# The low-weight pass over a 64-row tail, run as two 64-row array tiles side by side

**Profile.** One profiled execution on the slowest core, in us unless ns is written; L12 is line 12 of the kernel. 1 busy time (PEld: TensorE's weight loads), 2 busy tenths in 40 slices (PEclk: granted clock), 3 DMA queues, 4 the chain that ended last, 5 costly groups with the idle time before them and its releaser, 6 DMA issues.

```text
span 1277.0 us, 16553 instructions
## 1 busy us (share of the span) xinstructions
PE 1225.4 (96%) x5312; PEld 981.9 (77%) x5312; DVE 884.2 (69%) x1207; ACT 714.0 (56%) x1264; POOL 743.7 (58%) x546
## 2 busy tenths in 40 slices
PE   0899999999999999999999999999999999999998
PEld 0578787887878878787787878878787787878886
DVE  6858759576695866769577685866869577695442
ACT  2676565655555555565655655555564655656554
POOL 7786555555555555555555555555555555565554
PEclk9999999999999999999999999999999999999999
DMA  5230001000000000000000010000000000000000
GB/s 156 60 113 9 32 13 34 0 16 31 16 31 12 4 31 16 31 12 28 6 16 31 12 34 12 4 31 16 31 12 10 24 16 31 12 0 8 4 1 25
DMA packets 13870, 31.37 MB, mean 25 GB/s; under 512 B 1316, under 2 KB 7586, under 8 KB 13856
## 3 DMA queue, kind: packets, MB, share of 16 engines
q1 hardware_dynamic: 13856, 31.19, 7.5%
HBM read 24.89 MB, written 6.29 MB: 24 GB/s over the span
## 4 chain that ended last, share of the span: by engine, by line
POOL 46%; issue 36%; PE 14%; DVE 2%; POOLq 1%; DMA 1%; ACT 0%; SPq 0%; DVEq 0%
POOL g_lo L788 45%; PE acc_tail L315 1%; PE h L292 1%; PE h L299 1%; PE acc_main L317 1%; PE acc_main L316 1%; PE h L293 1%; PE h L296 1%; PE h L300 1%; PE acc_main L309 1%; PE acc_tail L310 1%; POOLq L787 1%; DVE tap L624 1%; DVE conv L604 1%; DMA x_tile<-in_x 1%
## 5 line engine op out<-in xcount | busy, mean ns | idle before, releaser
L788 POOL TENSOR_TENSOR g_lo<-g_full,g_hi 128x512 fp32r<-128x512 f32 x511 | 698.1, 1367 | 518.9 <-ACT g_hi L422 518.8
L422 ACT ACTIVATE g_hi<-g_full 128x512 fp32r<-128x512 f32 x512 | 322.2, 629 | 129.9 <-DVE g_full L644 119.6
L631 DVE TENSOR_SCALAR pre<-h 128x512 f32<-128x512 f32 x240 | 166.0, 692 | 256.7 <-PE h L300 256.6
L408 ACT ACTIVATE pre<-pre 128x512 f32<-128x512 f32 x240 | 151.9, 633 | 235.2 <-DVE pre L631 234.9
L411 ACT ACTIVATE pre<-h 128x512 f32<-128x512 f32 x256 | 152.0, 594 | 152.8 <-PE h L300 152.5
L644 DVE SCALAR_TENSOR_TENSOR g_full<-pre,h 128x512 f32<-128x512 f32 x256 | 172.8, 679 | 88.0 <-ACT pre L411 88.0
L315 PE MATMUL acc_tail<-g_lo,out_tail 128*128 128x512 f32 x512 | 206.3, 403 | 16.4 <-POOL g_lo L788 14.7
L292 PE MATMUL h<-feed_hi,in_lo 128*128 128x512 f32 x512 | 205.1, 401 | 0.8 <-ACT feed_hi L433 0.8
L299 PE MATMUL h<-feed_tail,in_tail_hi 128*128 128x512 f32 x512 | 202.9, 396 | 0.0
L293 PE MATMUL h<-feed_hi,in_hi 128*128 128x512 f32 x512 | 202.7, 396 | 0.0
L309 PE MATMUL acc_main<-g_hi,out_lo 128*128 128x512 f32 x512 | 202.4, 395 | 0.0
(11 more groups left out here) (69 smaller groups left out, 1097.4 us busy)
## 6 DMA issues: line engine op xcount, KB each, us to landing
x_tile<-in_x SPq DMA_DIRECT2D x14, 960.0 KB
result<-o_tile SPq DMA_DIRECT2D x16, 384.0 KB, 2.3
stage_out<-in_moe_w_out SPq DMA_DIRECT2D x8, 384.0 KB, 4.4
stage_in<-in_moe_w_in SPq DMA_DIRECT2D x8, 256.0 KB, 3.2
stage_tail<-in_moe_w_in SPq DMA_DIRECT2D x16, 128.0 KB, 3.7
gen<-in_weight_gen SPq DMA_DIRECT2D x16, 112.0 KB, 2.0
x_tile<-in_x SPq DMA_DIRECT2D x1, 768.0 KB
x_tile<-in_x SPq DMA_DIRECT2D x2, 283.5 KB
```

The source lines that it names most:

```text
L422: nc.scalar.activation(g_hi[:, f % RING, :], g_full[:, f % RING, :], ACT.Copy).then_inc(hi_ready, 1)
L788: nc.gpsimd.tensor_tensor(g_lo[:, slot, :], g_full[:, slot, :], g_hi[:, slot, :].bitcast(F32), ALU.subtract).then_inc(lo_ready, 1)
```

**Timings so far.**

| | before |
|---|---|
| median of 3 runs | 1279.29 us (1278.55 to 1279.58) |
| span of the profiled execution | 1277.0 us |
| mean granted TensorE clock | 0.999 |
| TensorE matmul busy (PE) | 1225.4 us, 96%, 5312 instructions |
| TensorE weight load busy (PEld) | 981.9 us, 77% |
| VectorE (DVE) | 884.2 us, 69% |
| ScalarE (ACT) | 714.0 us, 56% |
| GpSimd (POOL) | 743.7 us, 58% |
| L300 matmul, the low-weight tail pass | 512 times, mean 395 ns |

**Reference program.**

```python
def _moe_ref(x, w_in, w_out):
    h = x @ w_in                      # (8192, 192) @ (192, 2048)
    g = np.where(h > 0.0, h, 1.0 * (np.exp(np.minimum(h, 0.0)) - 1.0))
    return (g @ w_out).astype(np.float32)

def _moe2_ref(x, w_in, w_out):
    h = x @ w_in
    relu6 = np.clip(h + 3.0, 0.0, 6.0)
    g = h * relu6 / 6.0
    return (g @ w_out).astype(np.float32)

def reference(...):
    x = _attn_ref(...).reshape(8192, 192)
    x = _moe_ref(x, moe_w_in, moe_w_out)
    return _moe2_ref(x, moe2_w_in, moe2_w_out)
```

**Change tried.** In even steps the low-weight tail pass becomes two matmuls of 64 weight rows each, in array rows 0 to 63 and 64 to 127. The first takes the lower 64 rows of in_tail_lo and of feed_tail into this step's h bank. The second takes the upper 64 rows of in_tail_lo, for the next step's weights, and a new tile feed_twin into the next step's h bank, which it starts. The odd steps have no low-weight tail pass of their own, and their first matmul accumulates. feed_twin holds in its rows 64 to 127 a second copy of the tail's high part; ScalarE writes it, one more activation per tile and layer. The product of the tail's two low parts, which the full 128-row pass had with it, is no longer computed. Before the pair TensorE waits for hi_ready of step q - 3, since the next step's bank must be free; that wait stood right behind this place before. y_low and z_low become one buffer, low.

```diff
@@ -112,8 +112,9 @@
         feed_hi = [sb(f"feed_hi{i}", [P, cols], F32R) for i in range(2)]
         feed_lo = [sb(f"feed_lo{i}", [P, cols], F32R) for i in range(2)]
         feed_tail = [sb(f"feed_tail{i}", [P, cols], F32R) for i in range(2)]
+        feed_twin = [sb(f"feed_twin{i}", [P, cols], F32R) for i in range(2)]
         y_raw = sb("y_raw", [P, cols])
-        y_low = sb("y_low", [tail, cols])
+        low = sb("low", [tail, cols])
         y_sum = sb("y_sum", [tail, cols])
 
         pre = sb("pre", [P, RING, cols])
@@ -281,24 +281,36 @@
 
         @block.tensor
         def _(pe):
-            def first_product(f, layer, feed, t):
+            def first_product(q, f, layer, feed, t):
 
                 w = slice(f * P, (f + 1) * P)
-                hi, lo, stacked = feed_hi[feed], feed_lo[feed], feed_tail[feed]
+                hi, lo, stacked, twin = feed_hi[feed], feed_lo[feed], feed_tail[feed], feed_twin[feed]
                 bank = h_bank[f % RING]
-                hi_done, lo_done, parts = (x_hi_ready, x_ready, 3) if layer == 0 else (y_hi_ready, y_ready, 2)
+                hi_done, lo_done, parts, his = (x_hi_ready, x_ready, 3, 4) if layer == 0 else (y_hi_ready, y_ready, 2, 3)
+                even = f % 2 == 0
                 if f == 0:
-                    pe.wait_ge(hi_done, parts * t + 1)
-                nc.tensor.matmul(bank[:, :], in_lo[:, layer, w], hi[:, :], start=True, stop=False)
+                    pe.wait_ge(hi_done, his * t + 1)
+                nc.tensor.matmul(bank[:, :], in_lo[:, layer, w], hi[:, :], start=even, stop=False)
                 nc.tensor.matmul(bank[:, :], in_hi[:, layer, w], hi[:, :], start=False, stop=False)
                 if f == 0:
                     pe.wait_ge(lo_done, parts * t + 1)
                 nc.tensor.matmul(bank[:, :], in_hi[:, layer, w], lo[:, :], start=False, stop=False)
                 if f == 0:
                     pe.wait_ge(lo_done, parts * t + parts)
-                nc.tensor.matmul(bank[:, :], in_tail_hi[:, layer, w], stacked[:, :], start=False, stop=False)
-                nc.tensor.matmul(bank[:, :], in_tail_lo[:, layer, w], stacked[:, :], start=False, stop=True
-                                 ).then_inc(h_ready, 1)
+                last = nc.tensor.matmul(bank[:, :], in_tail_hi[:, layer, w], stacked[:, :], start=False, stop=not even)
+                if even:
+
+
+                    if f == 0:
+                        pe.wait_ge(hi_done, his * t + his)
+                    if not isinstance(q, int) or q >= LAG:
+                        pe.wait_ge(hi_ready, q - LAG + 1)
+                    n = slice((f + 1) * P, (f + 2) * P)
+                    last = nc.tensor.matmul(bank[:, :], in_tail_lo[0:tail, layer, w], stacked[0:tail, :],
+                                            start=False, stop=True, tile_position=(0, 0))
+                    nc.tensor.matmul(h_bank[(f + 1) % RING][:, :], in_tail_lo[tail:P, layer, n], twin[tail:P, :],
+                                     start=True, stop=False, tile_position=(tail, 0))
+                last.then_inc(h_ready, 1)
 
             def second_product(q, f, layer, acc):
 
...
-                    first_product(f, layer, feed, t)
+                    first_product(q, f, layer, feed, t)
...
@@ -426,10 +438,13 @@
                     act.wait_ge(x_turned, t + 1)
                 if part == 0:
                     src, dst = acc_main[acc][:, :], feed_hi[feed][:, :]
-                else:
+                elif part < 3:
                     u = part - 1
                     src = acc_tail[acc][u * tail:(u + 1) * tail, 0:cols // 2].rearrange("p (c k) -> p c k", c=2)
                     dst = even_odd(feed_tail[feed][0:tail, :], u)
+                else:
+                    act.wait_ge(x_hi_ready, 4 * t + 3)
+                    dst, src = feed_twin[feed][tail:P, :], feed_tail[feed][0:tail, :].bitcast(F32)
                 nc.scalar.activation(dst, src, ACT.Copy).then_inc(x_hi_ready, 1)
 
             def soften(t):
@@ -442,19 +457,20 @@
                 if part == 0:
                     act.wait_ge(acc_ready, phase_no)
                 dst, src = [(y_raw[:, :], acc_main[acc][:, :]),
-                            (y_low[:, :], acc_tail[acc][tail:P, :])][part]
+                            (low[:, :], acc_tail[acc][tail:P, :])][part]
                 nc.scalar.activation(dst, src, ACT.Copy).then_inc(y_copied, 1)
 
             def round_y(t, feed, part):
                 act.wait_ge(y_summed, t + 1)
-                dst, src = [(feed_hi[feed][:, :], y_raw[:, :]), (feed_tail[feed][0:tail, :], y_sum[:, :])][part]
+                dst, src = [(feed_hi[feed][:, :], y_raw[:, :]), (feed_tail[feed][0:tail, :], y_sum[:, :]),
+                            (feed_twin[feed][tail:P, :], y_sum[:, :])][part]
                 nc.scalar.activation(dst, src, ACT.Copy).then_inc(y_hi_ready, 1)
 
...
-            for part in range(3):
+            for part in range(4):
                 round_x(0, 0, 1, part)
...
-                    round_x(1, 0, 0, 2)
+                    for part in range(2, 4):
+                        round_x(1, 0, 0, part)
...
-                if 9 <= f < 11:
+                if 9 <= f < 12:
                     round_y(0, 1, f - 9)
...
-                    if 2 <= f < 4:
+                    if 2 <= f < 5:
                         round_y(t + 1, 1, f - 2)
...
-                dve.wait_ge(x_hi_ready, 3 * t + part + 1)
+                dve.wait_ge(x_hi_ready, 4 * t + part + 1)
...
-                dve.wait_ge(y_hi_ready, 2 * t + part + 1)
+                dve.wait_ge(y_hi_ready, 3 * t + part + 1)
...
```

More of the change, by code:

```diff
@@ L124, in build_program @@
         z_main = sb("z_main", [P, cols])
-        z_low = sb("z_low", [tail, cols])
         z_tail = sb("z_tail", [P, cols // 2])
@@ L456, in copy_z @@
                     act.wait_ge(acc_ready, phase_no)
-                src, dst = [(acc_tail[acc][tail:P, :], z_low), (acc_main[acc][:, :], z_main)][part]
+                src, dst = [(acc_tail[acc][tail:P, :], low), (acc_main[acc][:, :], z_main)][part]
                 nc.scalar.activation(dst[:, :], src, ACT.Copy).then_inc(z_copied, 1)
@@ L525, in during_l2 @@
                     if f == 13:
-                        round_x(t + 2, 0, 0, 2)
+                        for part in range(2, 4):
+                            round_x(t + 2, 0, 0, part)
                 def during_l1(f):
-                    if 2 <= f < 4:
+                    if 2 <= f < 5:
                         round_y(t + 1, 1, f - 2)
@@ L663, in sum_y @@
                 dve.wait_ge(y_copied, 2 * (t + 1))
-                nc.vector.tensor_tensor(y_sum[:, :], acc_tail[acc][0:tail, :], y_low[:, :], ALU.add
+                nc.vector.tensor_tensor(y_sum[:, :], acc_tail[acc][0:tail, :], low[:, :], ALU.add
                                         ).then_inc(y_summed, 1)
             def cut_y(t, feed, part):
-                dve.wait_ge(y_hi_ready, 2 * t + part + 1)
+                dve.wait_ge(y_hi_ready, 3 * t + part + 1)
                 if part == 0:
@@ L682, in sum_z @@
                     nc.vector.tensor_tensor(z_tail[half * tail:(half + 1) * tail, :], acc_tail[acc][0:tail, c],
-                                            z_low[:, c], ALU.add).then_inc(z_summed, 1)
+                                            low[:, c], ALU.add).then_inc(z_summed, 1)
             def cut_weight(n):
```

**Effect.** The edit cost 2.0% of the run time.

The changed kernel takes 1305.64 us (1304.76 to 1306.04, 4 runs) against 1279.43 us (4 runs) before: ratio 1.0202, 95% interval 1.019 to 1.0215. It is 26 us slower. The forecast was 1256 us, in a range that began at 1232 and ended at 1335 us: the time lies inside the range, but on the wrong side of the kernel before.

The account below looks back on a forecast made before the run. TensorE was taken to bound the kernel; 256 pairs at 0.38 us in place of 0.47 us save 23 us, giving 1256 us, with VectorE's perhaps a fifth to a third not taken off; range 1232 to 1335 us.

Parts of the forecast that it names:

- the length of the slot: At the half-array pair: two 0.19 us loads one after the other make it 0.38 us in place of 0.47 us.
- The strongest way to the other side: Around the pair: full/half change waits for matmuls in flight, 0.79 us for 0.70 us, 1302 us; slower by over 0.2%: 0.42.
- The far worse case: At the pair: weight loads too wait for the matmul in flight, up to 0.65 us a pair more, far above 1302 us.
- the whole 23 us: Saving over 256 pairs of low-weight tail passes, 0.09 us each, where TensorE is busy without a gap.
- a fifth to a third: Share of the saving perhaps taken back between 590 and 610 us, where VectorE is busier and TensorE waits.
- VectorE's stretch: Between 590 and 610 us: VectorE busy 9.97 of 10 us, TensorE loses 0.69 us; a quicker TensorE only waits longer.
- the 35 to 45 us: At the pair: the saving if the second weight load overlaps more than expected.
- the moved wait and the extra ScalarE copies: hi_ready wait one slot earlier, twin copy about 0.6 us per tile and layer on ScalarE: both cost little.

**Why the prediction was wrong.**

**The main cause.** The half-array pair does the work of two full low-weight passes in what should be one slot, but each visit to the half array breaks TensorE's stream twice. In the full stream a matmul starts every 0.233 us, with its weight load hidden. On the way into the half array and on the way out, the load starts no earlier than 0.33 and 0.43 us after the matmul before, together with its own matmul, which is recorded as 0.50 instead of 0.39 us. A pair costs about 0.17 us more than the two passes it replaces, 256 times, 44 us. What the kernel shows is 26 us, because TensorE's late starts elsewhere, most of them for GpSimd's g_lo, shrank from 31.5 to 15.0 us, counted from start to start over the whole trace (the view of waits, which sees only a part, has 14.7 and 5.5 us). With everything of the change kept, but both passes on the full array, the kernel took 1276.1 us; with the pair 1305.6 us.

**The step that failed: the length of the slot.** I put the pair at 0.38 us in place of 0.47 us, from two loads of 0.19 us one behind the other. The two loads start within 10 ns of each other and the two matmuls too, and with the second half matmul left out the kernel took 1305.45 us, the same. So the second load, which made my slot 0.15 us longer, costs nothing, and the passage, which I had put at nothing and left to the other side, is what counts. From the last full matmul ahead of the pair (L300) to the second one behind it (L322) the trace after has 1.10 us against 0.93 us; I had a gain of 0.09 us in that place and there is a loss of 0.17 us.

**The strongest way to the other side was the true one, but its number is near by luck.** I gave it as a matmul that must run out its 0.40 us before the array passes over, 0.79 us for what took 0.70 us, with 1302 us; measured 1305.64 us. The starts are 0.33 and 0.43 us apart, 0.76 us in all, so the matmul ahead doesn't run out its recorded 0.40 us on the way in. Each of the two passages is 0.10 us of delay and 0.10 us of a load that isn't hidden, the second of which shows only in the start after the matmul behind the pair; 0.40 us less the 0.23 us of the slot saved is 0.17 us a pair and not 0.09 us. That the time still came out near 1302 us is due to the 16.5 us of late starts that went, which I had not counted. The far worse case, up to 0.65 us a pair more, did not come; I gave no row for that figure, and none shows it. Nor does the forecast itself follow from its own text: 1256 us takes the whole 23 us off and nothing back for VectorE, where I had written a fifth to a third. With the pair issued three times in a row each further pair cost 0.22 us, so the tile pair itself isn't slow either; one half-array matmul in every step, 512 passages in place of 256, took 1459 us, 0.35 us each; and two passes of 96 rows in place of 128 cost nothing (1275.7 us). It is the passage; whether 64 rows alone bring it, or the tile position given with them, stays open. The Trainium skill, "TensorEngine Tiling (Array Packing)", section Tiling Modes, says that a change of the tiling mode, not of the tile, drains the engine; the starts 0.33 and 0.43 us apart in place of 0.233 us agree with it. The Trainium skill, same page, section Overview (Theoretical Speedup), gives up to 2 times for a dimension of 64 or less; here that holds inside the mode alone, where a pair takes 0.22 us in place of two full passes of 0.233 us each.

**What was right.** TensorE bounds the kernel. VectorE's stretch would have taken back a part of any gain: with the odd steps' pass simply left out, 19 full matmuls per two steps, the kernel took 1238.9 us, 37 us less than 1276 us where 60 us of slots had gone, so a little over a third was taken back. That agrees with the 35 to 45 us that I gave for a pair whose loads overlap. And the moved wait and the extra ScalarE copies cost nothing in all (1276.1 us with them and full passes), although the profile names g_hi as what ended the idle time ahead of the pair: with full passes behind the same wait there is no gap in 240 of 256 places.

**A second thing I missed.** The same stretch works in both directions. The price of a place is fixed, 0.17 us from start to start, but where TensorE waits for g_lo anyway a slower TensorE waits less, so what the kernel pays isn't proportional: over the 1276.1 us with full passes, pairs in every fourth step cost 6.5 us, all of them 29.5 us; 128 pairs in the first layer's phases, where VectorE doesn't convolve, cost 19 us, and 128 in the second layer's, where it does, 10 us. With VectorE's convolution spread over one more step, so that late starts were down from 28.4 to 17.0 us, the pairs cost 37 us. I had read 14.7 us of waits for g_lo from the view of waits; from start to start the matmuls that read g_lo were 26.3 us late, so there was more to hide in than the view shows.

**A better kernel.** The order that the change brought, with full passes and no second copy, and with the convolution spread, takes 1264.9 us, 1.2% less than before and 41 us less than the changed kernel. Collecting two different pairs in one visit, or running all matmuls in half tiles so that the mode would hardly ever change, wasn't tried.

**What to carry to other kernels.**

Count the changes of the tiling mode before counting the slots that packing saves: here a visit to half tiles cost about 0.40 us on top of its own slots (0.17 us net, and 0.23 us that the pair saves), so a visit with one pair loses. By these numbers a visit with two different pairs would win 0.46 - 0.40 = 0.06 us; that is an estimate, and no run had such a kernel. A saving on the bounding engine should be checked with the work simply left out; that costs one run and gives the ceiling (37 us here, not 60). Waits are better taken from the distances between starts than from idle time when matmuls overlap. And reordering full matmuls, with the engine behind them reordered too, gave what packing did not.

**What the hardware showed that I had not expected.**

- Two half-array weight loads start within 10 ns of each other, and the two matmuls as well; a second tile in a visit cost nothing (1305.45 and 1305.64 us).
- A weight load is not hidden across a change between full and half tiles: the matmul behind it is recorded with 0.50 in place of 0.39 us, on both sides. The same is seen behind a wait with full tiles alone, in 33 places of the kernel before. Inside the half mode the load is hidden again, at 0.23 us from start to start.
- Passes of 96 rows between passes of 128 cost nothing: 1275.7 us against 1276.1 us with 128 rows.
- The releaser that the profile names can be a bystander: g_hi "ended" the idle time of the pair's load in 120 of 256 places, and the gap stood also in the kernel with one half-array matmul per step, which had no such wait.
